# Attention products on 64 by 64 quarters of the array, with token halves exchanged for half of the heads

## The diff under test

Every attention product becomes a 64 by 64 product. A chunk's 128 tokens are split into two halves (`u` is 0 or 1), and each of scores, values and update runs once per half; the state read was 64 by 64 already. Scores with the key tokens of half 1 are made only for the query tokens of half 1, since the mask is zero elsewhere, so that a masked tile has 384 columns and not 512, and one DVE instruction masks all. For heads 2, 3, 6 and 7 the two token halves of V and K are exchanged on the host (and the tables and score rows with them), so that in each pass every PSUM bank is written from one row half of the array. The mapping of rows to banks turns over between the passes; new semaphores `y_part` and `state_part` hold the second pass until the one before it has landed. For the last chunk, four more products write the part that is left out into the unused columns of Y. Matmul instructions per middle chunk go from 64 to 112 (each float32 product is two). The order on PE is: scores(n+1), read, update 0, values 0, update 1, values 1.

```diff
@@ -39,6 +39,7 @@
 QUADS = G1 + G2
 WR, HR = 4, 3
 RING = 5
+SLOTS = 2 * P + 2 * D
 FIRST = 3
 HELD = NCH - 6
 LAST_FREED = (NCH - RING) % RING
@@ -118,9 +119,35 @@
     return slice(D * half, D * half + D)
+def turned_over(h):
+    return h // 2 % 2
+def token_rows(h, u):
+    half = u ^ turned_over(h)
+    return slice(D * half, D * half + D)
+def score_cols(h, u):
+    j = h // 4
+    return slice(2 * P + D * j, 2 * P + D * j + D) if u else slice(P * j, P * j + P)
+def state_at(h):
+    return h // 2 % 2, h // 4
 def updates_by(n):
     b, c = divmod(n, CH)
     return (CH - 1) * b + min(c + 1, CH - 1)
+def y_parts(n):
+    return 2 * n - (n + CH - 1) // CH
 def units_at(m, slot):
...
@@ -262,12 +291,12 @@
         qkv_sb = sb("qkv_sb", [P, RING, 4, DM], scope=att)
         spare = sb("spare", [P, SPARE, 2, N], F32R, scope=att)
         y_sb = sb("y_sb", [P, 3, DM], scope=att)
-        masked = sb("masked", [P, 2, 2, DM], scope=att)
+        masked = sb("masked", [P, 2, 2, SLOTS], scope=att)
         decay_y = sb("decay_y", [P, 2, 2 * P], scope=att)
         k_dec = sb("k_dec", [P, 2, DM], scope=att)
-        mask_sb = sb("mask_sb", [P, 2, DM], scope=att)
+        mask_sb = sb("mask_sb", [P, 2, SLOTS], scope=att)
         tables_sb = sb("tables_sb", [P, CH * (H + PAIRS) + H], scope=att)
-        state = sb("state", [P, 2, PAIRS, D], scope=att)
+        state = sb("state", [P, 2, 2, 2, D], scope=att)
         att.close()
         hid = sb("hid", [P, Q1, 4, N])
@@ -281,12 +310,12 @@
         identity_sb = raw[:, 0, 1, 0, 0:P]
         last_flat = raw[:, 1, 0].rearrange("p z n -> p (z n)")
         scores_ps = [X, Y]
-        state_ps = R[:, 0, 0:PAIRS * D]
+        state_ps = R[:, :, 0:2 * D].rearrange("p b (a e) -> p b a e", a=2)
         decay_ps = R[:, 1, :].rearrange("p (b d) -> p b d", b=2)
         rows_sb = y_sb[0:H].rearrange("p a b -> p (a b)")[:, 0:DM + P]
         decay_k_sb = tables_sb[:, 0:CH * H].rearrange("p (c h) -> p c h", c=CH)
         decay_s_sb = tables_sb[:, CH * H:CH * (H + PAIRS)].rearrange("p (c a) -> p c a", c=CH)
-        back_sb = tables_sb[:, CH * (H + PAIRS):].rearrange("p (f a) -> p f a", f=2)
+        back_sb = tables_sb[:, CH * (H + PAIRS):].rearrange("p (u f a) -> p u f a", u=2, f=2)
         ones_sb, causal_sb = (masked[:, 1, 0, P * i:P * i + P] for i in range(2))
         QT, KT, V, K = range(4)
...
@@ -812,68 +845,118 @@
         @block.tensor
         def _(pe):
-            def scores(n):
...
+            def scores(n, u):
+                if not u:
+                    pe.wait_ge(*qk_ready(n))
                 for h in range(H):
...
+                    rows, at = head_rows(h), P * (h // 2)
+                    mm = nc.tensor.matmul(scores_ps[n % 2][token_rows(h, u), h % 2, score_cols(h, u)],
+                                          qkv_sb[rows, n % RING, KT, at + D * u:at + D * u + D],
+                                          qkv_sb[rows, n % RING, QT, at + D * u:at + P],
+                                          start=u == 0 and h < 4, stop=True, skip_group_check=True)
+                if u and n == NCH - 1:
+                    for h in range(4):
+                        rows, at = head_rows(h), P * (h // 2)
+                        mm = nc.tensor.matmul(Y[token_rows(h, u), h % 2, SLOTS:N],
+                                              qkv_sb[rows, n % RING, KT, at:at + D], qkv_sb[rows, n % RING, QT, at:at + P],
+                                              start=False, stop=True, skip_group_check=True)
+                if u:
+                    mm.then_inc(scores_done, 1)
             def y_place(n, h):
                 p = h // 2
                 return y_ps(n)[y_rows(h), p % 2, P * (p // 2):P * (p // 2) + P]
+            def read(n):
+                b, c = divmod(n, CH)
+                pe.wait_ge(state_ready, (CH - 1) * b + c)
+                if c < CH - 1:
+                    pe.wait_ge(y_copied, n)
+                for h in range(H):
+                    at = P * (h // 2)
+                    mm = nc.tensor.matmul(y_place(n, h), state[head_rows(h), c % 2, state_at(h)[0], state_at(h)[1], :],
+                                          qkv_sb[head_rows(h), n % RING, QT, at:at + P],
+                                          start=h < 4, stop=False, skip_group_check=True)
+                mm.then_inc(y_part, 1)
+            def values(n, u):
+                c = n % CH
+                if not u:
+                    if n < FIRST and c == 0:
+                        pe.wait_ge(*chunk_ready(n))
+                    pe.wait_ge(masked_ready, n + 1)
+                if u or c:
+                    pe.wait_ge(y_part, y_parts(n) + (2 if u and c else 1))
+                for h in range(H):
+                    rows = token_rows(h, u)
+                    mm = nc.tensor.matmul(y_place(n, h)[:, D * u:], qkv_sb[rows, n % RING, V, h * D:(h + 1) * D],
+                                          masked[rows, c % 2, h % 2, score_cols(h, u)],
+                                          start=c == 0 and u == 0 and h < 4, stop=u == 1, skip_group_check=True)
+                if u:
+                    mm.then_inc(chunk_done, 1)
+                else:
+                    mm.then_inc(y_part, 1)
+            def update(n, u):
+                b, c = divmod(n, CH)
+                if not u:
+                    if n < 2:
+                        pe.wait_ge(k_first, n + 1)
+                    else:
+                        pe.wait_ge(k_scaled, (CH - 1) * b + c - 1)
+                    if n < FIRST and c:
+                        pe.wait_ge(*chunk_ready(n))
+                    if n == 0:
+                        pe.wait_ge(decay_set, 1)
+                    elif c == 0:
+                        pe.wait_ge(state_ready, (CH - 1) * b)
+                        pe.wait_ge(y_copied, n)
+                else:
+                    pe.wait_ge(state_part, (CH - 1) * b + c + 1)
+                for h in range(H):
+                    rows, cols = token_rows(h, u), slice(D * h, D * h + D)
+                    mm = nc.tensor.matmul(state_ps[head_rows(h), state_at(h)[0], state_at(h)[1], :],
+                                          k_dec[rows, c % 2, cols], qkv_sb[rows, n % RING, V, cols],
+                                          start=c == 0 and u == 0 and h < 4, stop=c == CH - 2 and u == 1,
+                                          skip_group_check=True)
+                mm.then_inc(state_done if u else state_part, 1)
             def attend(n):
...
+                c = n % CH
                 if c == 0:
+                    if n + 1 < NCH and n:
+                        scores(n + 1, 0)
+                        scores(n + 1, 1)
                     if n:
...
+                        pe.wait_ge(y_copied, n - 1)
+                    values(n, 0)
+                    update(n, 0)
+                    values(n, 1)
+                    update(n, 1)
+                elif c < CH - 1:
+                    scores(n + 1, 0)
+                    scores(n + 1, 1)
+                    read(n)
+                    update(n, 0)
+                    values(n, 0)
+                    update(n, 1)
+                    values(n, 1)
+                elif n + 1 < NCH:
+                    read(n)
+                    scores(n + 1, 0)
+                    values(n, 0)
+                    scores(n + 1, 1)
+                    values(n, 1)
                 else:
...
+                    read(n)
+                    values(n, 0)
+                    values(n, 1)
             def zeros(count):
@@ -882,15 +965,14 @@
             pe.wait_ge(zeroed, 1)
             zeros(2)
-            scores(0)
-            scores(1)
+            scores(0, 0)
+            scores(0, 1)
             pe.wait_ge(rows_loaded, 16)
             nc.tensor.matmul(R[:, 1, :], rows_sb[:, DM:], rows_sb[:, 0:DM], start=True, stop=True)\
                 .then_inc(decay_placed, 1)
-            attend(0)
-            for n in range(1, NCH):
-                if n + 1 < NCH:
-                    scores(n + 1)
+            scores(1, 0)
+            scores(1, 1)
+            for n in range(NCH):
                 attend(n)
             def three(dst, left_hi, left_lo, right_hi, right_lo, start):
@@ -1385,18 +1467,16 @@
                 dve.wait_ge(scores_done, n + 1)
                 if n > 1:
                     dve.wait_ge(chunk_done, n - 1)
-                for i in range(2):
-                    op = nc.vector.tensor_tensor(masked[:, n % 2, i, :], scores_ps[n % 2][:, i, :],
-                                                 mask_sb[:, i, :], ALU.mult)
-                op.then_inc(masked_ready, 1)
+                nc.vector.tensor_tensor(masked[:, n % 2], scores_ps[n % 2][:, :, 0:SLOTS], mask_sb[:], ALU.mult)\
+                    .then_inc(masked_ready, 1)
             def move_state(n):
                 b, c = divmod(n, CH)
                 dve.wait_ge(state_done, (CH - 1) * b + (c + 1))
```

(45 more changed lines are left out.)

## The computation

```python
def _attn_ref(q, k, v):                       # (4, 8, 768, 64) each
    gamma = 1.0 - 2.0 ** (-5.0 - np.arange(H))
    state = zeros((B, H, D, D))
    for t in range(S):
        state = gamma[None, :, None, None] * state + einsum('bhd,bhe->bhde', k[:, :, t], v[:, :, t])
        y[:, :, t] = einsum('bhd,bhde->bhe', q[:, :, t], state) / sqrt(D)

x = y.transpose(0, 2, 1, 3).reshape(B * S, H * D)
x = (maximum(x @ moe_w_in, 0) ** 2) @ moe_w_out                    # 512 -> 2048 -> 512
xn = x / sqrt(mean(x * x) + 1e-6) * rms_g
out = (silu(xn @ w_gate) * (xn @ w_val)) @ moe2_w_out               # 512 -> 1536 -> 512
```

## Where the time went without the edit

| what | value |
| --- | --- |
| time, median of 3 runs | 1062.2 us (1061.98 to 1062.58) |
| span of the profiled execution | 1060.5 us (no time of its own is on record for it) |
| PE busy | 1050.8 us, 99% of the span |
| DVE, ACT, POOL busy | 882.0, 609.2, 331.8 us |
| granted PE clock | 1.00 throughout |
| first product of the feed-forward layers | at 84.49 us |
| chain that ended last | PE 96%, DMA 3% |
| DMA in the first four of 40 slices (26.5 us each) | 9 tenths busy or more, 365, 414, 419, 417 GB/s |

### Profiler output for the unedited kernel

One profiled execution on the slowest core, in us unless ns is written; L12 is line 12 of the kernel. 1 busy time (PEld: TensorE's weight loads), 2 busy tenths in 40 slices (PEclk: granted clock), 3 DMA queues, 4 the chain that ended last, 5 costly groups with the idle time before them and its releaser, 6 DMA issues.

```text
span 1060.5 us, 15146 instructions
## 1 busy us (share of the span) xinstructions
PE 1050.8 (99%) x5742; PEld 870.1 (82%) x5742; DVE 882.0 (83%) x935; ACT 609.2 (57%) x879; POOL 331.8 (31%) x244
## 2 busy tenths in 40 slices
PE   8989999999999999999999999999999999999999
PEld 6878888888888888888888888888888888888887
DVE  5887989879779878789899988978886986978696
ACT  4875765557664666654674645556445555544453
POOL 1864550005530015430034554005444102544000
DMA  9999568654438644365642335632225751140456
GB/s 365 414 419 417 206 230 267 214 191 139 179 126 273 216 144 156 139 258 195 221 146 96 119 120 219 217 120 81 60 65 154 261 194 60 46 117 21 138 192 186
DMA packets 82759, 195.74 MB, mean 185 GB/s; under 512 B 30584, under 2 KB 39416, under 8 KB 75648
## 3 DMA queue, kind: packets, MB, share of 16 engines
q1 hardware_dynamic: 76960, 189.74, 51.4%
q10 hardware_dynamic: 5728, 5.04, 1.4%
HBM read 152.17 MB, written 42.48 MB: 184 GB/s over the span
## 4 chain that ended last, share of the span: by engine, by line
PE 96%; DMA 3%; SPq 0%; issue 0%; ACT 0%
PE Y L898 13%; PE Y L900 13%; PE Y L899 13%; PE X L898 9%; PE Z L898 9%; PE Z L900 9%; PE X L899 9%; PE Z L899 9%; PE X L900 9%; DMA qkv_sb<-qkv 3%; PE Z L849 1%; PE X L820 1%; PE Y L820 1%; PE R L873 1%; PE Z L839 1%; PE R L849 0%
## 5 line engine op out<-in xcount | busy, mean ns | idle before, releaser
L743 POOL TENSOR_TENSOR w_ops<-raw_w,w_ops 128x512 fp32r<-128x512 f32 x90 | 127.9, 1421 | 497.1 <-ACT w_ops L1027 497.0
L1091 ACT CAST ops<-hid 128x1024 fp32r<-128x1024 f32 x147 | 154.6, 1054 | 155.6 <-PE Y L900 53.3
L1492 DVE TENSOR_TENSOR ops<-hid,ops 128x1024 fp32r<-128x1024 f32 x147 | 179.9, 1226 | 37.9 <-ACT ops L1091 37.4
L743 POOL TENSOR_TENSOR w_ops<-sums_w,w_ops 128x512 fp32r<-128x512 f32 x120 | 167.4, 1398 | 120.9 <-ACT w_ops L1027 120.3
L898 PE MATMUL Y<-ops,w_ops 128*128 128x512 f32 x360 | 140.1, 389 | 0.0
L900 PE MATMUL Y<-ops,w_ops 128*128 128x512 f32 x360 | 140.1, 389 | 0.0
L899 PE MATMUL Y<-ops,w_ops 128*128 128x512 f32 x360 | 140.1, 389 | 0.0
L1116 ACT ACTIVATE gt<-gt 128x512 f32<-128x512 f32 x72 | 45.1, 633 | 111.7 <-DVE gt L1712 38.9
L898 PE MATMUL Y<-ops 128*128 128x512 f32 (+1 forms) x264 | 100.3, 380 | 0.0
L899 PE MATMUL Y<-ops 128*128 128x512 f32 (+1 forms) x264 | 100.1, 379 | 0.0
L900 PE MATMUL Y<-ops 128*128 128x512 f32 (+1 forms) x264 | 100.1, 379 | 0.0
(11 more groups left out here) (182 smaller groups left out, 2249.4 us busy)
## 6 DMA issues: line engine op xcount, KB each, us to landing
ops<-item_scratch SPq DMA_DIRECT2D x147, 512.0 KB, 3.4
raw_w<-w_f SPq DMA_DIRECT2D x30, 1024.0 KB, 5.2
qkv_sb<-qkv SPq DMA_DIRECT2D x17, 1024.0 KB, 9.6
item_scratch<-hid SPq DMA_DIRECT2D x30, 512.0 KB, 3.3
y_scratch<-hid SPq DMA_DIRECT2D x12, 512.0 KB, 5.8
raw<-y_scratch SPq DMA_DIRECT2D x3, 2048.0 KB, 9.6
raw<-w_b SPq DMA_DIRECT2D x5, 1024.0 KB, 4.9
out<-hid SPq DMA_DIRECT2D x36, 128.0 KB, 5.3
```

The costliest lines, as they stand in the source:

```text
L743: nc.gpsimd.tensor_tensor(w_ops[:, k, 1], front_w_source(m, k), f32(w_ops[:, k, 0]), ALU.subtract).then_inc(w_lo, 1)
L1091: nc.scalar.copy(hop_at(bk, n)[:, 0], hid[:, 2 * g:2 * g + 2, OPERAND[k], :])\
L1492: nc.vector.tensor_tensor(hop[:, 1], hid[:, 2 * g:2 * g + 2, OPERAND[k], :], f32(hop[:, 0]), ALU.subtract).then_inc(own_lo if bk.own_place ...
```

## Forecast, written ahead of the run

PE and DMA were taken to bound the attention: last chunk landed at 75 to 76 us plus about 4 us of products, ending near 80 instead of 84.5. The feed-forward only shifts, giving 1058.5 us, range 1055 to 1066.

## Measured

Run time went up by 3.0%.

The changed kernel takes 1094.64 us (median of 4 runs, 1091.85 to 1095.76) against 1062.39 us (4 runs, 1061.98 to 1063.07): ratio 1.0299, 95% interval 1.0285 to 1.0314. It is 32 us slower, where 1058.5 us (1055 to 1066) had been forecast. The profiled execution took 1091.85 us; its span is 1090.1 us, 29.6 more than before.

What follows compares the result with a forecast made beforehand.

Steps and rivals of the forecast that it cites:

- The price of a product: Attention on PE: 48 matmuls at 26 ns and 64 of 64 columns at 13 to 26 ns, 2.1 to 2.9 us a chunk.
- the sum of products: PE per middle attention chunk: reads, full and 64-column scores and values, updates, together 2.1 to 2.9 us, before about 3.2.
- two caps: Attention: waiting for the result copy gives 2.7 to 3.1 us a chunk; DMA lands the last chunk at 75 to 76 us.
- The DMA term: Attention: 24 MB of chunks, 3 MB weights, 3 MB results at 412 GB/s put the last landing at 75 to 76 us.
- a forecast gain of 4 us: Attention ends near 80 us instead of 84.5 and the feed-forward shifts with it; faster by over 0.2%: 0.60.
- The other way out: Attention: 64-column matmuls start no faster than 31 ns apart, 12 us more in all, 1074 us; slower by over 0.2%: 0.18.
- the DMA-bound limit: Attention: DMA lands the last chunk at 75 to 76 us, its products need about 4 us more, end near 80.
- The main rival: Experiments' theory B: quarter products, waits between passes or order on PE cost the attention's time themselves; no chance given.

## Review

### Why the prediction was wrong

- **What decided it.** In the changed kernel TensorE runs out of instructions. They arrive by DMA in packets of 16,384 bytes, one for every 254 recorded matrix instructions (weight loads and matmuls), and the next one came only every 5.3 us on average during the attention. Before, PE needed 6.9 us on average for such a block (128 instructions and 3.2 us in most chunks), so each packet was there in time. With 224 instructions a chunk and 2.8 us of work, it used a block up in about 3.2 us and then stood still, up to 3.0 us at a time: 28.8 us of stops, 253 to 254 recorded instructions apart, each of the 14 larger ones ending 1.2 to 1.6 us after a packet had landed. The attention ended at 113.84 us instead of 84.49, and that is the whole loss. PE's idle time grew by 26.0 us and its busy time by 3.4.
- **Shown by runs.** With 96 small matmul and weight-load instructions added to 20 of the 24 chunks of the old kernel, old products and old order, the same stops appear (14.5 us, 254 to 256 instructions apart or a multiple); the time is 1092.0 us (one run), of which the added products themselves are the larger part. With the same number added per chunk in a form so slow that a chunk took 7 us, there is no stop. With the update alone put back to whole products, 640 instructions fewer, the changed kernel takes 1086.1 us and has 16 us of stops. With chunk loads cut from 1 MB to 64 KB it takes 1080.5 us, 14 less, though with full loads it never waited for a chunk; the old kernel gains 3.
- **The price of a product was right.** The forecast put 2.1 to 2.9 us on PE per middle chunk, 2.7 to 3.1 with a wait of 0.2 to 0.3 us for the result copy. In one chunk at full clock, the one between the state reads at 44.00 and 48.44 us, it was 2.76 us once the stop of 1.68 us is taken out. Matmuls of 64 columns on quarters took 0.44 us for 16, at 237 ns for one: 14 ns from start to start on average, the low end of the 13 to 26 assumed. Four start 6 to 7 ns apart, and the next four some 38 ns later. The Trainium skill, "TensorE: Matmul & The Clock Gate", section "Wait — 56ns, not 53.3ns?", says that start-to-start never drops below about 25 ns however small the product is; for products on four quarters this trace doesn't agree, with its 14 ns. One-column products that all went to one place did start 25 to 26 ns apart.
- **The step that failed.** After the sum of products the forecast named two caps, the result copy and the landing of the last chunk (75 to 76 us, and the attention's end near 80). The sum took for granted that PE always has its next instruction, a term put at nothing without a reason: the number of instructions went from 64 to 112 matmuls a chunk, and no term asked how fast instructions can be delivered, though the profile page of the old kernel had the instruction queue (46 packets, 0.3% of the DMA time, which looks like nothing). The DMA term was treated as bandwidth; what counted was how long one small packet took to come. It began to move 3.0 us into a block on average, moved for about 1 us, and PE went on some 1.4 us after that: 5.3 us a block, where the products needed 3.2. The supply cost 28.8 us and turned a forecast gain of 4 us into a loss of 32.
- **The other way out was named with the wrong mechanism.** The forecast offered 1074 us for the case that small matmuls don't start faster than 31 ns apart. They did; the loss came from elsewhere and was nearly three times that.
- **Why the DMA-bound limit did no harm.** That chunks can't arrive before 75 us was never tested in the changed kernel: PE was so late that it didn't wait for a chunk once, and the DMA engines, full before, moved 333 GB/s instead of 400 up to the attention's end.
- **The clock adds little.** The granted clock stayed at 1.00 in the old kernel; in the changed one it was at 0.5 (1.2 of 2.4 GHz) for 27.3 us of the attention, in seven stretches that begin in a stop or within 2 us after one. PE's busy time therefore rose by 3.4 us although the products are shorter. A stop isn't needed for it: in the old kernel with the slow one-column products PE was busy throughout and the clock was at half for 34 us of the attention. In the changed kernel the clock adds little to the end, since the next packet sets the pace: in the block at 107 to 112 us, at half clock, PE was at work most of the time and the next block still began 1.3 us after a landing. It costs fully only where it reaches the feed-forward: for 4.9 us with the update put back, where products then came 0.43 us apart instead of 0.23, and for 3.4 us with chunk loads halved.
- **The main rival is out as main cause, and what stays open.** That the quarter products, the waits between their passes or the order on PE cost the time would leave stops out of the old forms and would leave the load cut without effect; neither holds. The waits between passes show as 0.2 us of idle time, and start times put another 2 to 3 us on them, hidden in busy time (an estimate from 0.1 us a chunk). What makes a packet start late when the DMA engines are nearly free (2.6 us into a block at a share of 0.10, chunk loads cut) isn't settled, nor when exactly it is asked for. The changed attention less its stops ends at 85.0 us (113.84 less 28.8), with its 27.3 us at half clock still in it and no wait for chunks. That is an estimate, and the old kernel's end was 84.49. So whether the new form would be faster with instructions always at hand wasn't shown.

### What to carry to other kernels

Count instructions per microsecond on an engine, not only its busy time: here up to about 254 matrix instructions in 7 us were supplied in time and 254 in 3.2 us were not, with DMA traffic near its limit; with chunk loads cut to 64 KB and the DMA engines at a share of 0.40, a block came every 4.3 us. Splitting products into smaller tiles that run side by side nearly doubles the count for the same arithmetic; on a stretch that loads hard at the same time the gain turns into stops. In a profile the signature is "issue" idle time that begins in the middle of a row of equal instructions, comes back after a constant number of them, and ends 1.2 to 1.6 us after a packet of the instruction queue has landed.

### What the runs showed of the hardware

- An instruction packet of 16,384 bytes took 0.9 to 2.1 us to move, and PE's first instruction out of it ran 1.2 to 1.6 us after the landing at every stop of over 0.6 us, in all five kernels with such stops.
- Data traffic delays that packet. In the old kernel it started 2.9 us into a block on average (eight blocks, DMA engines full), and 0.5 us with chunk loads cut to 64 KB (the DMA share from 20 to 65 us was 0.38).
- Quarter matmuls of one column (48 in 0.88 us, 191 ns for one) start 15 ns apart on average, as those of 64 columns do (14 ns): below 64 columns nothing was gained.
- One-column float32 matmuls that add to one and the same place start 25 to 26 ns apart, nearly twice as far as those spread over four quarters. Going over to them from a product with 128 columns took 203 ns from start to start, and 93 ns back.
- The granted clock fell to half for 34 us in an attention in which PE was busy for 176.3 of 178.0 us, so idle time isn't the only thing before a fall.
